# Feature tiles kept in PSUM banks of their own, and a block's last tiles put between output tiles, in attention followed by two MLPs

## What was changed

The four tiles C no longer live in SBUF. Each is put together in a PSUM bank pair kept for it (`HBANK`, banks 0 and 1), squared there and split from there; in the first MLP ScalarE first writes the rectified tile to `relu` in SBUF, and VectorE multiplies PSUM by it. There is one such pair, so a tile C waits until `h_lo` of the tile before it is written. The products have four banks (2 to 5) instead of six, which the blocks use in turn, and wait for other readers. In the first MLP the last two tiles' work (`h_lo` of C21, all of C12) stands between the first output tiles of B; with the experts `h_lo` of C12 does. In the attention VectorE takes a minimum of negated scores instead of a maximum, so that no negation is needed; adding 1e-9 to the sums goes to ScalarE, the weight sums of the first group and the first difference of x go to GpSimd. The splits of x and of the weights are put at other points of ScalarE's and GpSimd's order.

```diff
@@ -74,8 +74,10 @@
     A11, S2, A12, S3, S1, A22, S4 = range(FORMS)
     B11, T2, B21, T3, T1, T4, B22 = range(FORMS)
     M1, M6, M2, M7, M5, M4, M3 = range(FORMS)
-    X, Y, Z = 2, 4, 0
-    PRODUCT_BANK = [X, Y, X, Y, Z, X, Y]
+    BANKS = [2, 4]
+    PRODUCT_BANK = [0, 1, 0, 1, 0, 1, 0]
+    HBANK = 0
     BBANK = 6
     C11, C22, C21, C12 = range(4)
...
+            def first_t():
+                pool.wait_ge(s_att, PAIRS // 2)
+                blocks, b12 = x_blocks(0)
+                nc.gpsimd.tensor_tensor(t_form[:, 0, T1, :, :], b12, blocks[B11], ALU.subtract).then_inc(s_t, 1)
...
@@ -535,39 +569,50 @@
                     act.wait_ge(s_m, products(t, M1, u))
                     if t > 0:
                         act.wait_ge(s_c, 8 * (t - 1) + u + 1)
-                    nc.scalar.activation(m1[:, u, :], ps[:, X + u, 0:HT], ACT.Copy).then_inc(s_m1, 1)
+                    nc.scalar.activation(m1[:, u, :], ps[:, bank(t, M1, u), 0:HT], ACT.Copy).then_inc(s_m1, 1)
+            def rectified(t, q):
+                for u in range(2):
+                    act.wait_ge(s_c, tile_count(t, q, u))
+                    nc.scalar.activation(relu[:, u, :], ps[:, HBANK + u, 0:HT], ACT.Relu).then_inc(s_relu, 1)
             def h_high(t, q):
                 for u in range(2):
-                    dst = h_tile(h_hi, t % 2, q, u)
+                    dst, src = h_tile(h_hi, t % 2, q, u), ps[:, HBANK + u, 0:HT]
                     if moe1(t):
-                        act.wait_ge(s_sq, 8 * t + 2 * q + u + 1)
-                        nc.scalar.activation(dst, cc[:, u, q, :], ACT.Copy).then_inc(s_h_hi, 1)
+                        act.wait_ge(s_sq, tile_count(t, q, u))
+                        nc.scalar.activation(dst, src, ACT.Copy).then_inc(s_h_hi, 1)
                     else:
-                        act.wait_ge(s_c, 8 * t + 2 * q + u + 1)
-                        nc.scalar.activation(dst, cc[:, u, q, :], ACT.Relu).then_inc(s_h_hi, 1)
-            WA_WITH = {1: [0], 3: [1, 2], 4: [3, 4], 5: [5, 6]}
-            X_WITH = {4: [0], 6: [1, 2], 7: [3, 4, 5, 6]}
+                        act.wait_ge(s_c, tile_count(t, q, u))
+                        nc.scalar.activation(dst, src, ACT.Relu).then_inc(s_h_hi, 1)
+            WA_WITH = {1: [0], 2: [1], 3: [2, 3], 4: [4, 5], 5: [6]}
...
                 if n > 1:
                     att_out(n - 2)
                 exps(n, 0, halves(n)[1])
+                if n == NP - 1:
+                    x_high(0, 1)
                 exps(n, 1, range(len(blocks_of(n))))
                 for k in WA_WITH.get(n, []):
                     wa_high(0, k)
-                for k in X_WITH.get(n, []):
...
             for q in (C22, C21, C12):
+                rectified(0, q)
                 h_high(0, q)
             for kind, t in ORDER[1:]:
                 s = t // 2
@@ -578,19 +623,21 @@
                     continue
                 first_product(t)
                 if t % 2 == 1:
-                    wb_high(s, 0)
-                    wb_high(s, 1)
-                h_high(t, C11)
-                if t % 2 == 1:
-                    wb_high(s, 2)
-                    wb_high(s, 3)
+                    for d in range(KT):
+                        wb_high(s, d)
                 if t == BLOCKS1:
                     for k in range(FORMS):
                         x_high(3, k)
-                for q in (C22, C21, C12):
+                for q in (C11, C22, C21, C12):
+                    if moe1(t):
+                        rectified(t, q)
+                    if t % 2 == 1 and s + 1 < SUBS and q in (C21, C12):
+                        wa_high(s + 1, 0 if q == C21 else 2)
                     h_high(t, q)
+                    if t % 2 == 1 and s + 1 < SUBS and q == C21:
+                        wa_high(s + 1, 1)
                 if t % 2 == 1 and s + 1 < SUBS:
-                    for k in range(FORMS):
+                    for k in range(3, FORMS):
                         wa_high(s + 1, k)
...
                             in1=mask_local[:, min(i, 1), :] if local else mask_strided[0:qw_i, 0:kw_i],
-                            scale=SCALE, scalar=LOWEST, op0=ALU.add, op1=ALU.max,
-                            accum_out=smax[0:qw_i, n % 2, 0, h, i:i + 1])
+                            scale=-SCALE, scalar=HIGHEST, op0=ALU.add, op1=ALU.min,
+                            accum_out=smin[0:qw_i, n % 2, h, i:i + 1])
                 ins.then_inc(s_max, 1)
-                if at == 0:
-                    return
-                dve.wait_ge(s_max, 2 * n + 2)
-                nc.vector.tensor_scalar(smax[0:qw, n % 2, 1, :, 0:nb], smax[0:qw, n % 2, 0, :, 0:nb],
-                                        -1.0, None, ALU.mult).then_inc(s_negmax, 1)
-            def sum_recip(n, h):
+            def recip(n, h):
                 nb, qw = len(blocks_of(n)), blocks_of(n)[0][1]
-                total, eps, recip = (ssum[0:qw, n % 2, h, i, 0:nb] for i in range(3))
-                dve.wait_ge(s_exp, 2 * n + h + 1)
-                nc.vector.tensor_scalar(eps, total, 1e-9, None, ALU.add).then_inc(s_sum, 1)
                 dve.wait_ge(s_sum, 2 * n + h + 1)
-                nc.vector.reciprocal(recip, eps).then_inc(s_recip, 1)
+                nc.vector.reciprocal(ssum[0:qw, n % 2, h, 2, 0:nb], ssum[0:qw, n % 2, h, 1, 0:nb]).then_inc(s_recip, 1)
             def pT_copy(n, h):
...
-            def c_block(t, q):
-                for u in range(2):
-                    if q == C11:
-                        dve.wait_ge(s_m, products(t, M2, u))
-                        bank, other = X, m1
...
-                    nc.vector.tensor_tensor(cc[:, u, q, :], ps[:, bank + u, 0:HT], other[:, u, :], ALU.add)\
-                        .then_inc(s_c, 1)
-            def square(t, q):
-                for u in range(2):
-                    dve.wait_ge(s_c, 8 * t + 2 * q + u + 1)
-                    c = cc[:, u, q, :]
-                    nc.vector.scalar_tensor_tensor(out=c, in0=c, scalar=0.0, in1=c, op0=ALU.max, op1=ALU.mult)\
...
-            def h_low(t, q):
-                for u in range(2):
-                    hi, lo = h_tile(h_hi, t % 2, q, u), h_tile(h_lo, t % 2, q, u)
...
-                        nc.vector.tensor_tensor(lo, cc[:, u, q, :], hi.bitcast(F32), ALU.subtract)\
-                            .then_inc(s_h_lo, 1)
-                    else:
...
+            def c_block(t, q, u):
+                if t == 0 and q == C11:
+                    dve.wait_ge(s_pT, 4 * NP)
+                else:
+                    dve.wait_ge(s_h_lo, tile_count(t, q, u) - 2)
...
+                nc.vector.tensor_tensor(ps[:, HBANK + u, 0:HT], ps[:, bank(t, k, u), 0:HT], other[:, u, :], ALU.add)\
+                    .then_inc(s_c, 1)
+            def square(t, q, u):
+                dve.wait_ge(s_relu, tile_count(t, q, u))
+                c = ps[:, HBANK + u, 0:HT]
+                nc.vector.scalar_tensor_tensor(out=c, in0=c, scalar=0.0, in1=relu[:, u, :], op0=ALU.max,
+                                               op1=ALU.mult).then_inc(s_sq, 1)
...
+                    nc.vector.tensor_tensor(lo, ps[:, HBANK + u, 0:HT], hi.bitcast(F32), ALU.subtract)\
+                        .then_inc(s_h_lo, 1)
+                else:
+                    nc.vector.scalar_tensor_tensor(out=lo, in0=ps[:, HBANK + u, 0:HT], scalar=0.0,
+                                                   in1=hi.bitcast(F32), op0=ALU.max, op1=ALU.subtract)\
+                        .then_inc(s_h_lo, 1)
...
-                sum_recip(n, 0)
+                if n == NP - 1:
+                    t_forms(0, T2, T4, T3)
+                recip(n, 0)
                 if n > 0:
                     pT_copy(n - 1, 1)
-                if n == 1:
-                    sums(S1, S3)
-                if n == 2:
-                    sums(S2, S4)
-                if n == 5:
-                    t_forms(0, T1)
-                if n == 6:
-                    t_forms(0, T2, T4, T3)
                 if n < NP - 1:
                     scores_max(n + 1, 1)
-                sum_recip(n, 1)
-            second_sum(0)
+                recip(n, 1)
...
                 if kind == "A":
-                    second_sum(t)
-                    c_block(t, C11)
+                    for u in range(2):
+                        second_sum(t, u)
+                    if t == BLOCKS1:
+                        t_forms(3, T4, T3)
                     if moe1(t):
-                        square(t, C11)
-                    if t == BLOCKS1:
-                        t_forms(3, T4)
-                    third_sum(t)
-                    if t == BLOCKS1:
-                        t_forms(3, T3)
-                    h_low(t, C11)
-                    rest_of_block(t)
+                        for u in range(2):
+                            c_block(t, C11, u)
+                        square(t, C11, 0)
+                        third_sum(t, 0)
+                        square(t, C11, 1)
+                        third_sum(t, 1)
```

(182 more changed lines are left out.)

80 lines of the change are left out of this document (43 added, 37 removed).

## The computation

```python
# q, k, v: (2, 8, 576, 64); stride = 32
mask_local   = (rel >= 0) & (rel < stride)                    # heads 0..3
mask_strided = (rel >= 0) & (pos[None, :] % stride == pos[:, None] % stride)  # heads 4..7
scores = np.where(masks[None], scale * q @ k.transpose(0, 1, 3, 2), -1e9)
attn = np.exp(scores - scores.max(-1, keepdims=True))
attn = attn / (attn.sum(-1, keepdims=True) + 1e-09)
x = (attn @ v).transpose(0, 2, 1, 3).reshape(1152, 512)

h = np.maximum(x @ w_in, 0.0)                                 # first MLP, 512 -> 2048 -> 512
x = h * h @ w_out

p = domain_probs / (domain_probs.sum(-1, keepdims=True) + 1e-09)
for e in range(4):                                            # second MLP, 4 experts, 512 -> 1024 -> 512
    h = np.maximum(x @ w1[e], 0.0)
    out += p[:, e:e + 1] * (h @ w2[e])
```

## The kernel as it stood

| engine | busy us | share of the span | instructions |
|---|---|---|---|
| TensorE, matmuls (PE) | 630.4 | 91% | 4164 |
| TensorE, weight loads (PEld) | 587.3 | 85% | 4164 |
| VectorE (DVE) | 426.3 | 62% | 1001 |
| ScalarE (ACT) | 224.4 | 32% | 589 |
| GpSimd (POOL) | 299.9 | 43% | 245 |

### Its profile

The page is one execution under the profiler, slowest core; times in us unless marked ns, Lnnn a source line. Parts: engine busy times, 40 slices in busy tenths (PEclk is TensorE's granted clock), DMA queues, the critical chain, the costliest instruction groups (busy, mean ns, idle before and its releaser), DMA issues.

```text
span 691.0 us, 10915 instructions
## 1 busy us (share of the span) xinstructions
PE 630.4 (91%) x4164; PEld 587.3 (85%) x4164; DVE 426.3 (62%) x1001; ACT 224.4 (32%) x589; POOL 299.9 (43%) x245
## 2 busy tenths in 40 slices
PE   7777648898988979897999999999999999999998
PEld 6667648898988979896899899889988998899886
DVE  4887995837557466559564466366546654664462
ACT  3797333214114113334322314215123233151220
POOL 2478765315404603659723533616516335343020
PEclk9998969999999989998999999999999999999999
DMA  8351002101101101200110301101101102020012
GB/s 315 97 155 63 1 0 66 57 1 62 62 1 61 62 1 45 78 1 1 62 62 1 102 23 61 62 1 62 62 0 62 61 28 95 0 62 1 1 43 94
DMA packets 16483, 35.84 MB, mean 52 GB/s; under 512 B 2864, under 2 KB 3120, under 8 KB 16432
## 3 DMA queue, kind: packets, MB, share of 16 engines
q1 hardware_dynamic: 16432, 35.15, 15.2%
HBM read 32.79 MB, written 2.36 MB: 51 GB/s over the span
## 4 chain that ended last, share of the span: by engine, by line
PE 74%; DVE 18%; ACT 4%; issue 3%; DVEq 0%; POOL 0%; ACTq 0%; POOLq 0%
PE ps L921 24%; PE ps L923 24%; PE ps L922 24%; DVE h_lo L727 4%; DVE cc L719 4%; DVE cc L712 3%; ACT prob L485 2%; DVE prob L609 1%; PE ps L918 1%; DVE h_lo L730 1%; DVE t_form L678 1%; DVE probT L634 1%; PE ps L871 1%; DVE u L694 1%; ACT h_hi L545 1%
## 5 line engine op out<-in xcount | busy, mean ns | idle before, releaser
L921 PE MATMUL ps<-xf_hi,wa_hi 128*128 128x288 f32 x672 | 202.2, 301 | 19.5 <-ACT m L538 13.6
L922 PE MATMUL ps<-xf_lo,wa_hi 128*128 128x288 f32 x672 | 200.7, 299 | 0.0
L923 PE MATMUL ps<-xf_hi,wa_lo 128*128 128x288 f32 x672 | 199.8, 297 | 0.0
L406 POOL TENSOR_TENSOR wb_lo<-raw_b,wb_hi 128x512 fp32r<-128x512 f32 x48 | 64.0, 1356 | 206.8 <-ACT wb_hi L517 206.8
L921 PEld LDWEIGHTS ps<-xf_hi,wa_hi 128*128 128x128 f32 x672 | 128.3, 191 | 21.4 <-issue 20.7
L922 PEld LDWEIGHTS ps<-xf_lo,wa_hi 128*128 128x128 f32 x672 | 128.6, 191 | 0.5
L923 PEld LDWEIGHTS ps<-xf_hi,wa_lo 128*128 128x128 f32 x672 | 128.8, 192 | 0.0
L923 PE MATMUL ps<-wb_hi,h_lo 128*128 128x512 f32 x288 | 112.3, 390 | 0.0
L922 PE MATMUL ps<-wb_lo,h_hi 128*128 128x512 f32 x288 | 112.3, 390 | 0.0
L921 PE MATMUL ps<-wb_hi,h_hi 128*128 128x512 f32 x288 | 112.1, 389 | 0.0
L770 DVE SCALAR_TENSOR_TENSOR y<-ps,p_norm,y 128x512 f32<-128x512 f32 (+1 forms) x64 | 47.3, 740 | 94.7 <-PE ps L923 94.7
(11 more groups left out here) (75 smaller groups left out, 895.0 us busy)
## 6 DMA issues: line engine op xcount, KB each, us to landing
raw_a<-in_wa SPq DMA_DIRECT2D x48, 256.0 KB, 3.7
raw_b<-in_wb SPq DMA_DIRECT2D x24, 512.0 KB, 4.8
q_buf<-in_q SPq DMA_DIRECT2D x8, 288.0 KB, 4.1
k_buf<-in_k SPq DMA_DIRECT2D x8, 288.0 KB, 4.2
result<-y SPq DMA_DIRECT2D x8, 256.0 KB, 2.0
v_loc<-in_v_near SPq DMA_DIRECT2D x4, 384.0 KB, 4.2
v_str<-in_v_far SPq DMA_DIRECT2D x4, 320.0 KB, 5.1
result<-y SPq DMA_DIRECT2D x2, 128.0 KB, 1.8
```

The costliest lines, as they stand in the source:

```text
L406: nc.gpsimd.tensor_tensor(wb_lo[:, :, cols], raw_b[:, :, cols], wb_hi[:, :, cols].bitcast(F32), ALU.subtract).then_inc(s_wb_lo, 1)
L921: nc.tensor.matmul(dst, a_hi, b_hi, start=first, stop=False)
L922: nc.tensor.matmul(dst, a_hi, b_lo, start=False, stop=False)
L923: return nc.tensor.matmul(dst, a_lo, b_hi, start=False, stop=last)
```

## On the chip

Change in run time: -7.2%.

The changed kernel takes 643.54 us, median of four runs (642.85 to 643.84), against 693.18 us of the kernel before beside it: a ratio of 0.928, 95% interval 0.924 to 0.932, or 49.6 us less. The profiled execution has a span of 642.0 us.

A forecast was written before the change was run, and what follows sets the result against it. TensorE was taken to set the pace, VectorE to bound the attention. Gains of 15 (output-tile waits), 3 (step to experts), 6 (step out of attention), 3 (attention) and 5 (clock) sum to 32 us: 661 us, range 646 to 677.

The forecast's parts named there:

- First MLP and the clock: First MLP: 15 us won from TensorE's waits for output tiles plus 5 us from a higher granted clock.
- the wait for VectorE's output tiles: First MLP: of TensorE's 20.5 us waiting, about 15 won, some 0.7 us left in each of eight blocks.
- the clock: Whole first MLP: granted clock 0.93 from 300 to 350 us; fewer waits should give back 5 us, an estimate.
- The second cause: First MLP: VectorE's operations between SBUF tiles take up to 1553 ns through GpSimd's SBUF use; in PSUM near 450 ns.
- Step out of the attention: After the attention TensorE waits 13.1 us for the copy of M1, behind block 0's tiles on ScalarE; 6 us won.
- Step to the experts: Between first MLP and experts TensorE is busy 45.18 of 50 us; 3 us won.
- Attention: Attention, bound by VectorE: small additions, negations and weight sums, about 10 us, move to ScalarE and GpSimd; 3 us won.
- Experts: From 350 us on TensorE is busy all 50 of 50 us at clock 1.00; nothing to win, only new waits.
- The feared way to the other side: Single bank pair makes tiles C wait: 1.5 us more in each of 24 blocks, 705 us; slower given 0.03.

## Review

### Why the prediction was wrong, and what was right

The forecast was 661 us, 646 to 677; the kernel takes 643.54. The direction, the places and the main causes were right, and the size was too small: 32 us forecast, 49.6 measured. By the start of each block's first copy of M1, before and after:

- **First MLP and the clock: 20 us forecast, 29.8 measured** (25.5 from block 1 to 7, 4.3 from 7 to 8). This is the step that failed, by two terms. The first is the wait for VectorE's output tiles, 20.5 us in the kernel before: I counted 15 of them as won and left TensorE 0.7 us in each of eight blocks. All 20.5 are gone; TensorE is busy 119.60 of 119.60 us from block 2 to 7. The second is the clock: I gave it 5 us without working it out. Summed over the blocks of the kernel before (1 minus the granted clock, times the length, an estimate), the lower clock cost 8.6 us from block 1 to 7 and 1.6 to block 8, 10.2 in the first MLP, and all of it went.
- **The main cause of the outcome is the order of VectorE's work.** With only the last two tiles' work moved between the output tiles, and tiles C in SBUF as they were, the kernel before took 666.82 us: 26 us less, 22.0 of the 25.5 us from block 1 to 7.
- **The second cause was right too, and smaller.** The prediction had named long operations between SBUF tiles as the other reason for VectorE's lateness. With the order and the place of the kernel before, but GpSimd's splits of the weights cut short, the operations were shorter, TensorE's waits for output tiles fell from 20.5 to 11.8 us, and blocks 3 to 7 took 102.4 us instead of 112.5. The new order alone made it 97.7, and the whole change 95.7: the two gains overlap, and either one alone brought more than half of it.
- **A wait costs more than its length.** With TensorE's waits put back into the changed kernel, 30.0 us in waits of up to 4.1 us, the time grew by 49.4 us at a clock of 0.91; with half the delay, 11.0 us in waits up to 1.5 us, it grew by 14.9 us at 1.00. The sum had counted waits at their length and added a small amount for the clock.
- **The single bank pair costs, and PSUM and the order each pay for it.** With the single pair in SBUF and the old order the kernel takes 711.52 us, more than the kernel before. The order alone then brings it to 678.41, PSUM alone to 676.12, both to 643.54: some 33 us for the order and 35 for PSUM, which add up, less what the pair costs. What in the pair costs it (the hand-over from tile to tile, the rectified copy, four product banks instead of six) stays open.
- **Why PSUM helps.** Operations of VectorE with both inputs in SBUF had a median of 445 ns and took up to 2359 beside a busy GpSimd; the same operations with one input in PSUM took 467 ns at most. With GpSimd's operations cut in the kernel before, their means came down (685 to 513 ns with the experts), which shows the cause. The Trainium skill, page "SBUF — State Buffer", section "Who interferes with whom", says that a VectorE instruction with two SBUF inputs contends with a GpSimd instruction that reads SBUF, and that one with at most one such input, outside the modes that use two ports for one input, does not; the trace agrees, with 1553 against 443 ns in the same 32 us.
- **Step out of the attention: 6 forecast, 7.8 measured.** The mechanism was right: with the tiles back in SBUF it takes 31.0 us, with them in PSUM 21.4, in the old order as in the new.
- **Step to the experts: 3 forecast, 6.5 measured.** Same cause: with the tiles in PSUM but the old order, the two blocks take 38.0 us, as in the changed kernel, against 44.5 before. In the kernel before two `h_lo` together took 3.29 us there, beside GpSimd's splits of x, and the clock averaged 0.92:

```profile
312.15 3.29 DVE L730 SCALAR_TENSOR_TENSOR h_lo<-cc,h_hi 128x288 fp32r<-128x288 f32 x2
311.57 1.95 POOL L435 TENSOR_TENSOR xf_lo<-t_form,xf_hi 128x576 fp32r<-128x576 f32 x1
```

- **Attention: 3 forecast, 4.9 measured.** The term was too small, and its reason held for one part only. I had put it down to the small additions, the negations and the weight sums that leave VectorE. With the additions and negations put back alone the kernel took 644.71 us, about 1 us more, although they are 11.6 us of VectorE's time. With the weight sums and the first difference put back it took 646.54, so these are worth 3.0. The copy that dates the attention's end moves by up to 2.5 us between kernels with the same attention, so the remainder stays open.
- **Experts: nothing forecast, 0.0 measured** (303.9 us from block 10 to 23 in both). The feared way to the other side, a slower time of 705 us through the single pair, exists, but only with the tiles in SBUF and the old order (711.52 us).

### What to carry to other kernels

Where an engine feeds the critical one through two buffers, put its other work between the deliveries, not ahead of them; that brought 26 us here. Count the waits of TensorE with the clock that follows them: with waits of about 3.5 to 4.1 us a us of wait cost 1.65 us, with waits of up to 1.5 us 1.35, and a single wait of 2.4 us was followed in one block by about the half clock (0.57 over 4 us) and in another by the full one. A tile that VectorE reads twice beside a busy GpSimd is better kept in PSUM. Where a bank is scarce, test the shared bank together with the place and the order: alone it lost 21 us here, and with either one of the two it was a gain of 14 to 16.

### What was not expected of the hardware

Operations on two SBUF tiles kept a median of 445 ns while single ones took 2359 ns: a mean of 616 ns had looked like a slower operation. The clock's share of the loss was not in proportion to the waits: 11.0 us of waits in the first MLP went with a clock of 1.00, 30.0 us with 0.91. And a clock brought from 0.50 to 1.00 right after a 13 us wait was worth only 0.8 us in its block, since part of what TensorE won came back as a longer wait for VectorE, 3.1 us instead of 2.4.
